# Value matmuls with both halves in one, blocks of equal width, an earlier start, and weight chunks 8 to 15 split by POOL's transfers

## The edit

Six things change. The transposed probabilities' high and low part lie in one tile, pt. In the last passes of batches 1 to 3 one matmul moves both parts (twice 192 columns) where two moved 192 each, and VectorE adds three pieces in two steps. In set 0 the value product is made of three matmuls of 64 output rows each that sum in PSUM, where two made 128 rows, and ScalarE's fetch of the lower half is gone. From batch 1 on, the two blocks of a batch have 288 tokens each, where they had 256 and 320. The cumulated logarithms are made in two pieces, and the first two passes take their rows straight from SBUF. Hidden units 0 and 1 of the first block are made together, by part of x. For weight chunks 8 to 15 the high part is no longer copied by ScalarE: POOL issues a second transfer of the same chunk from DRAM into the fp32r tile. The list of times is set anew.

```diff
+CUM_PARTS = [(0, SPLIT_X), (SPLIT_X, S)]
...
-Shape = namedtuple("Shape", "tiles off q0 q1 kw first groups")
-
-
-def first_shape(q, tiles, off, groups):
-
-    return Shape(tiles, off, 0, q, q, 0, groups)
-
-
-def last_shape(q, tiles, off, groups):
-
-    return Shape(tiles, off, q, S, S, 2 * q, groups)
+Shape = namedtuple("Shape", "tiles off q0 q1 kw first both groups")
+
+
+def first_shape(q, tiles, off, both, groups):
+
+    return Shape(tiles, off, 0, q, q, 0, both, groups)
+
+
+def last_shape(q, tiles, off, both, groups):
+
+    return Shape(tiles, off, q, S, S, 2 * q, both, groups)
+
+
+def extra(shape):
+
+    return shape.q1 - shape.both
...
-    [first_shape(2 * P, (0, 1), (0, P),
+    [first_shape(2 * P, (0, 1), (0, P), 2 * P,
                  [[(0, 0, 0), (1, P, 2 * P)]]),
-     last_shape(2 * P, (2, 3, 4), (0, KEYS[2], KEYS[2] + KEYS[3]),
+     last_shape(2 * P, (2, 3, 4), (0, KEYS[2], KEYS[2] + KEYS[3]), S,
                 [[(0, 2 * P, 0), (3, 3 * P, S - 2 * P)],
                  [(4, 4 * P, P // 2), (1, 2 * P, P)],
                  [(2, 2 * P, 0)]])],
-    [first_shape(3 * P, (0, 1, 2), (0, P, 3 * P),
+    [first_shape(3 * P, (0, 1, 2), (0, P, 3 * P), 3 * P,
                  [[(0, 0, 0)],
                   [(1, P, 0), (2, 2 * P, 2 * P)]]),
-     last_shape(3 * P, (3, 4), (KEYS[2], KEYS[2] + KEYS[3]),
+     last_shape(3 * P, (3, 4), (KEYS[2], KEYS[2] + KEYS[3]), 3 * P,
                 [[(0, 3 * P, 0), (1, 3 * P, S - 3 * P)],
...
+def tokens(T):
+
+    first, middle = (T - 1) // 2 * S, SPLIT_X if T <= 2 else S // 2
+    return (first, first + middle) if T % 2 == 1 else (first + middle, first + S)
...
-SET0_LAST = -1.733
-SET0_EVERY = 2.267
+SET0_LAST = -1.492
+SET0_EVERY = 1.927
 SET1_FIRST = 4.6
 SET1_EVERY = 2.7
 SET_FIRST = -3.277
 SET_EVERY = 3.75
 SET_SLOT = 2.849
 W1_BEFORE = 0.98
-W1_LAG = 0.49
-W1_AHEAD = 3.798
-W1_LATER = 0.438
-W1_LATER_EVERY = 1.471
+W1_LAG = 0.481
+W1_AHEAD = 3.915
+W1_HIGH_AHEAD = 3.915
+W1_LATER = 0.383
+W1_LATER_EVERY = 1.461
 W1_LATER_LAG = 0.904
 ACTIVATE = 0.953
-G_HIGH = 1.405
-G_LOW = 2.198
-SUM = 0.813
-X_LOAD = (6.031, 2.288)
-X_HIGH = (5.651, 1.115)
-X_LOW = (4.4, 0.345)
-X_FIRST = ((-2.162, -2.636), (1.071, 1.118))
...
+G_HIGH = 1.573
+G_LOW = 2.236
+SUM = 0.844
+X_LOAD = (6.031, 1.93)
+X_HIGH = (5.289, 1.198)
+X_LOW = (4.4, 0.316)
+X_FIRST = ((-2.078, -2.551), (1.071, 1.118))
+Y_STORE = 1.192
...
-        steps += [(time, ("w_high", c)), (time + lag, ("w_low", c))]
+        steps += [(time + lag, ("w_low", c))]
+        steps += [(time, ("w_high", c))] if c < W1_FIRST else [(time - W1_HIGH_AHEAD, ("load_high", c))]
         steps += [(time - W1_AHEAD, ("load_w1", c))] if c > 0 else []
...
-                return SPLIT_X if T % 2 == 1 else S - SPLIT_X
+                return tokens(T)[1] - tokens(T)[0]
...
             def load_w1(c):
                 if c >= W_SEMS:
-                    sp.wait_ge(s_whi, c - W_SEMS + 1)
+                    w_low_wait(sp, c - W_SEMS)
                 sp.dma_start(w_raw[:, c, :], w1[c, :, :]).then_inc(s_w[c % W_SEMS], 16)
 
             def load_w2(c):
 
                 sp.wait_ge(s_u, UNITS * NBLK + (HALF + KC if c < HALF else UNITS))
-                sp.wait_ge(s_whi, FC + c - W_SEMS + 1)
+                if c >= W_SEMS:
+                    sp.wait_ge(s_whi, W1_FIRST + c - W_SEMS + 1)
                 sp.dma_start(w_raw[:, c, :], w2[c, :, :]).then_inc(s_w[c % W_SEMS], 16)
...
+            sp.wait_ge(s_rows, 2)
             sp.wait_ge(s_cum_lo, 1)
+            for n in range(2):
+                sp.dma_start(lo[D:D + 2, n, QW:QW + SPLIT_X].bitcast(F32),
+                             cum_parts[n:n + 1, :, 0:SPLIT_X].bitcast(F32)).then_inc(s_cum_in[n], 16)
+            load_w1(0)
+            sp.wait_ge(s_cum_lo, 2)
             sp.dma_start(cum_dram, cum_parts[:, :, :].bitcast(F32)).then_inc(s_cum_st, 16)
-            load_w1(0)
             sp.dma_start(alpha_sb[:, :], alpha).then_inc(s_alpha, 16)
             sp.wait_ge(s_cum_st, 16)
-            sp.wait_ge(s_rows, 2)
-            load_cum(0)
-            load_cum(1)
...
-                    for part in (pt_hi, pt_lo):
-                        last = nc.tensor.matmul(
-                            ps_o[:, n % 2, o0:o0 + w], v_st[:, n % 2, kt, :], part[:, G % 2, at:at + w],
-                            start=(kt == kts[0] and part is pt_hi), stop=(kt == kts[-1] and part is pt_lo))
+                    if n < H:
+                        for v0, part in ((0, 0), (0, 1), (D, 0)):
+                            last = nc.tensor.matmul(ps_o[0:D, n % 2, o0:o0 + w], v_st[:, n % 2, kt, v0:v0 + D],
+                                                    pt[:, G % 2, part, at:at + w],
+                                                    start=(kt == kts[0] and v0 == 0 and part == 0), stop=(kt == kts[-1] and v0 > 0))
+                        continue
+                    if extra(shape) > 0:
+
+                        to = ps_o[:, n % 2, 0:2 * extra(shape)].rearrange("p (a s) -> p a s", a=2)[:, :, o0:o0 + w]
+                        last = nc.tensor.matmul(to, v_st[:, n % 2, kt, :], pt[:, G % 2, :, at:at + w],
+                                                start=kt == kts[0], stop=kt == kts[-1])
+                        continue
+                    for part in range(2):
+                        last = nc.tensor.matmul(ps_o[:, n % 2, o0:o0 + w], v_st[:, n % 2, kt, :], pt[:, G % 2, part, at:at + w],
+                                                start=(kt == kts[0] and part == 0), stop=(kt == kts[-1] and part == 1))
                 last.then_inc(s_pv, 1)
...
+            def first_units(step):
+
+                for i in range(2):
+                    if step == ("hidden", 0, 0):
+                        w_low_wait(pe, i)
+                    for k in range(*X_PARTS[step[2]]):
+                        if i == 0 and k == X_PARTS[step[2]][0]:
+                            pe.wait_ge(s_xlo[step[2]], 1)
+                        for w, x in ((w_hi, x_hi), (w_hi, x_lo), (w_lo, x_hi)):
+                            last = nc.tensor.matmul(unit_bank(1, i), w[:, i, P * k:P * k + P], x[:, k, 0:width(1)],
+                                                    start=(k == 0 and x is x_hi and w is w_hi),
+                                                    stop=(k == KC - 1 and w is w_lo))
+                    if step == ("hidden", 0, 1):
+                        last.then_inc(s_u, 1)
...
+                if what[1:] in ((1, 0, 0), (1, 0, 1)) and kind == "hidden":
+                    first_units((kind, what[2], what[3]))
+                elif kind in ("hidden", "out"):
                     block_step(what[1], (kind, what[2], what[3]), 0 if what[1] == 1 else None)
...
-            act.wait_ge(s_clip, 1)
-            nc.scalar.activation(logf[:, :], f_sb[:, :], ACT.Ln).then_inc(s_log, 1)
+            for part, (c0, c1) in enumerate(CUM_PARTS):
+                act.wait_ge(s_clip, part + 1)
+                nc.scalar.activation(logf[:, c0:c1], f_sb[:, c0:c1], ACT.Ln).then_inc(s_log, 1)
...
                     h, t = n % H, x_head[:, buf, 0:qw]
-                    dve.wait_ge(s_ocopy, n + 1)
-
-                    to = x_raw[D * (h % 2):D * (h % 2) + D, h // 2, 0:qw] if n < H else t
-                    nc.vector.tensor_tensor(to, ps_o[0:D, buf, 0:qw], t, ALU.add).then_inc(s_join, 1)
+                    if n < H:
+
+                        dve.wait_ge(s_pv, groups(n + 1))
+                        nc.vector.tensor_copy(x_raw[D * (h % 2):D * (h % 2) + D, h // 2, 0:qw],
+                                              ps_o[0:D, buf, 0:qw]).then_inc(s_join, 1)
+                        return
+                    dve.wait_ge(s_ocopy, n + 1 - H)
+                    if extra(shape) == 0:
+                        nc.vector.tensor_tensor(t, ps_o[0:D, buf, 0:qw], t, ALU.add).then_inc(s_join, 1)
+                    else:
+                        nc.vector.tensor_tensor(t, ps_o[0:D, buf, 0:qw], t, ALU.add).then_inc(s_sum, 1)
+                        dve.wait_ge(s_sum, sum(extra(shape_of(k)) > 0 for k in range(n + 1)))
+                        nc.vector.tensor_tensor(t, ps_o[0:D, buf, qw:2 * qw], t, ALU.add).then_inc(s_join, 1)
...
             def w_low(c):
-                dve.wait_ge(s_whi, c + 1)
+                if W1_FIRST <= c < FC:
+                    dve.wait_ge(s_w[c % W_SEMS], 16 * (c // W_SEMS + 1))
+                    dve.wait_ge(s_w_cast[c % W_SEMS], 16)
+                else:
+                    dve.wait_ge(s_whi, c + 1 - (FC - W1_FIRST if c >= FC else 0))
                 nc.vector.tensor_tensor(w_lo[:, c % FC, :], w_raw[:, c % FC, :], w_hi[:, c % FC, :].bitcast(F32),
                                         ALU.subtract).then_inc(s_wlo, 1)
...
+            for c0, c1 in CUM_PARTS:
+                nc.vector.tensor_scalar(f_sb[:, c0:c1], f_sb[:, c0:c1], FMIN, 1.0, ALU.max, ALU.min).then_inc(s_clip, 1)
+            for part, (c0, c1) in enumerate(CUM_PARTS):
+                dve.wait_ge(s_log, part + 1)
```

(104 more changed lines are left out.)

## The computation

```python
# q, k, v: (4, 8, 576, 64); f: (4, 8, 576); model width 512, hidden width 2048
scores = scale * np.matmul(q, k.transpose(0, 1, 3, 2))
cum = np.cumsum(np.log(np.clip(f, 0.0001, 1.0)), axis=-1)
decay = cum[:, :, :, None] - cum[:, :, None, :]
scores = np.where(causal, -1000000000.0, scores + decay)
scores = scores - np.max(scores, axis=-1, keepdims=True)
attn = np.exp(scores)
attn = attn / (np.sum(attn, axis=-1, keepdims=True) + 1e-09)
x = np.matmul(attn, v)          # then to (2304, 512)
...
h = x @ w_in                    # layer 1
x = (np.maximum(h, 0.0) + alpha * np.minimum(h, 0.0)) @ w_out
...
h = x @ w_in2                   # layer 2
g = np.where(h >= 1, h, np.where(h <= -1, 0.0, (h + 1) ** 2 / 4))
out = g @ w_out2
```

## The kernel as it stood

| what | value |
|---|---|
| median of 3 runs | 1043.96 us (1043.39 to 1044.11) |
| profiled execution | 1045.08 us, span 1043.3 us |
| busy: PE, PE weight load | 1008.8 us (97%), 926.0 us (89%) |
| busy: DVE, POOL, ACT | 561.7, 556.2, 487.2 us |
| weight matmuls of both layers | chain that ended last: 29 + 29 + 10 + 10% of the span |
| value matmuls (ps_o, L603) | 6% of that chain |
| mean granted TensorE clock | 0.997 |
| HBM read, written | 58.78 MB, 13.78 MB |

### Its profile

One profiled execution on the slowest core, in us unless ns is written; L12 is line 12 of the kernel. 1 busy time (PEld: TensorE's weight loads), 2 busy tenths in 40 slices (PEclk: granted clock), 3 DMA queues, 4 the chain that ended last, 5 costly groups with the idle time before them and its releaser, 6 DMA issues.

```text
span 1043.3 us, 17719 instructions
## 1 busy us (share of the span) xinstructions
PE 1008.8 (97%) x6353; PEld 926.0 (89%) x6353; DVE 561.7 (54%) x1433; ACT 487.2 (47%) x1118; POOL 556.2 (53%) x540
## 2 busy tenths in 40 slices
PE   3589999999999999999999999999999999999998
PEld 2479999999999999999999998888888888888898
DVE  5687765665565566556555346552534425253344
ACT  6767865655665565665555233431313213131222
POOL 5668876676775776776676435722304213231322
PEclk9999999999999999999999999999999999999999
DMA  5552232332232332322321244002001101100010
GB/s 178 188 169 83 79 99 65 88 93 78 71 103 63 90 97 72 111 58 68 111 72 38 70 162 187 1 1 81 1 1 41 40 0 38 42 0 0 20 41 22
DMA packets 41534, 73.58 MB, mean 71 GB/s; under 512 B 4400, under 2 KB 24944, under 8 KB 41456
## 3 DMA queue, kind: packets, MB, share of 16 engines
q1 hardware_dynamic: 41456, 72.57, 22.6%
HBM read 58.78 MB, written 13.78 MB: 70 GB/s over the span
## 4 chain that ended last, share of the span: by engine, by line
PE 93%; DVE 3%; ACT 1%; issue 1%; DMA 0%; POOL 0%; SPq 0%; ACTq 0%; DVEq 0%
PE ps_u L638 29%; PE ps_u L624 29%; PE ps_s L638 10%; PE ps_s L624 10%; PE ps_o L603 6%; PE ps_t L590 5%; PE ps_s L575 3%; PE ps_s L577 3%; DVE w_lo L870 1%; DVE pt_lo L816 1%; DMA w_raw<-w 0%; DVE rden L810 0%; ACT x_head L705 0%; DVE x_raw L823 0%; ACT w_hi L734 0%
## 5 line engine op out<-in xcount | busy, mean ns | idle before, releaser
L956 POOL TENSOR_TENSOR g_lo<-g_tmp,g_hi 128x256 fp32r<-128x256 f32 (+2 forms) x208 | 200.5, 966 | 339.5 <-ACT g_hi L725 339.0
L624 PE MATMUL ps_u<-x_hi,w_hi 128*128 128x256 f32 (+2 forms) x672 | 216.3, 322 | 1.1 <-POOL x_lo L946 0.7
L638 PE MATMUL ps_u<-g_hi,w_hi 128*128 128x256 f32 (+2 forms) x672 | 214.3, 319 | 0.0
L624 PE MATMUL ps_u<-x_hi,w_lo 128*128 128x256 f32 (+2 forms) x672 | 212.7, 317 | 0.0
L624 PE MATMUL ps_u<-x_lo,w_hi 128*128 128x256 f32 (+2 forms) x672 | 212.3, 316 | 0.0
L638 PE MATMUL ps_u<-g_hi,w_lo 128*128 128x256 f32 (+2 forms) x672 | 211.4, 315 | 0.0
L638 PE MATMUL ps_u<-g_lo,w_hi 128*128 128x256 f32 (+2 forms) x672 | 210.5, 313 | 0.0
L730 ACT ACTIVATE g_tmp<-g_tmp,half_col 128x512 f32<-128x512 f32 (+1 forms) x80 | 54.6, 682 | 284.5 <-DVE g_tmp L841 284.5
L939 POOL TENSOR_TENSOR prob<-prob,rden 128x576 f32<-128x576 f32 (+4 forms) x160 | 127.0, 820 | 63.0 <-DVE rden L812 63.0
L725 ACT ACTIVATE g_hi<-g_tmp 128x256 fp32r<-128x256 f32 (+2 forms) x208 | 102.3, 493 | 78.2 <-DVE g_tmp L832 73.1
L624 PEld LDWEIGHTS ps_u<-x_hi,w_hi 128*128 128x128 f32 x672 | 128.0, 190 | 8.6 <-POOL x_lo L946 1.2
(11 more groups left out here) (75 smaller groups left out, 1863.7 us busy)
## 6 DMA issues: line engine op xcount, KB each, us to landing
qk_raw<-qk SPq DMA_DIRECT2D x48, 384.0 KB, 3.4
w_raw<-w SPq DMA_DIRECT2D x32, 512.0 KB, 5.6
v_raw<-v SPq DMA_DIRECT2D x32, 160.0 KB, 2.3
y<-y_sum SPq DMA_DIRECT2D x4, 1024.0 KB, 4.5
qk_raw<-qk SPq DMA_DIRECT2D x8, 448.0 KB, 3.4
x_raw<-y_scratch SPq DMA_DIRECT2D x4, 768.0 KB, 4.5
y_scratch<-y_sum SPq DMA_DIRECT2D x4, 640.0 KB, 4.4
v_raw<-v SPq DMA_DIRECT2D x24, 96.0 KB, 2.0
```

The costliest lines, as they stand in the source:

```text
L624: last = nc.tensor.matmul(unit_bank(T, u), w[:, fc, P * k:P * k + P], x[:, k, 0:n], start=(k == 0 and x is xh and w is w_hi), stop=(k == K ...
L638: last = nc.tensor.matmul(unit_bank(T, u), w[:, fc, DM + P * m:DM + P * m + P], x[:, c, 0:n], start=(c == 0 and w is w_hi and x is gh), st ...
L956: nc.gpsimd.tensor_tensor(gl[:, fc % HALF, 0:w], gt[:, fc % RING, 0:w], gh[:, fc % HALF, 0:w].bitcast(F32), ALU.subtract).then_inc(s_glo, 1)
```

## A guess before measuring

TensorE was taken to bound the kernel from about 80 us on, before that the set-up of pass 0, then ScalarE. Terms of 6, 0, 1.5, 2.5 and 1.5 us sum to 11.5 us, so 1032.5 us, range 1026 to 1040 us.

## On the chip

Faster: a run takes 0.79% less time than it did.

| | before | changed |
|---|---|---|
| median of 7 runs | 1043.96 us (1040.89 to 1044.68) | 1033.95 us (1032.70 to 1038.00) |
| ratio | | 0.9921, 95% interval 0.9900 to 0.9943 |
| span of the profiled execution | 1043.3 us | 1031.8 us |
| end of the first half of block 1 | 103.00 us | 102.43 us |
| end of block 2 | 220.36 us | 219.40 us |

The changed kernel's runs fall in two groups by their mean granted clock: four at 0.997 to 1.000 took 1032.70 to 1033.95 us, three at 0.995 took 1037.70 to 1038.00 us; the profiled execution is one of the first group. "End" of a block or half is here the start of VectorE's last operation on y_sum in it. The granted clock is the share of TensorE's full clock that the chip allowed.

A forecast was written before the change was run, and what follows sets the result against it.

The forecast's parts named there:

- the joined value matmuls: Last passes of batches 1 to 3: fewer, wider value matmuls save 0.25 us a pass, 6 us together.
- blocks of equal width: Blocks of 288 tokens: 288 columns lie on the line between 256 and 320, middle 133 ns, so nothing gained.
- the start: Before chunk 0's high part: weight transfer starts about 1.5 us earlier, score skips a store and load; 1.5 us.
- the eight passes of set 0: Batch 0: each loses a 0.39 us ScalarE fetch, gains 0.2 us of matmuls; ScalarE is the limit; about 2.5 us.
- weight chunks 8 to 15 together with the joined first hidden units: ScalarE loses eight splits of 1.05 us, TensorE partly idle from 70 to 80 us; with interleaved first units 1.5 us.
- the parts before 100 us: Start 1.5 us, batch 0 passes 2.5 us, chunks 8 to 15 with first units 1.5 us: 5.5 us.
- the strongest way to slower: Eight transfers each hold POOL 3.9 us, 31 us, a third hidden; g_lo late, about 1053 us; chance of slower 0.05.

## Looking back

### Why the prediction was right in its sum and wrong in three of its steps

The forecast was 1032.5 us, as a sum of 11.5 us: 6 from the joined value matmuls, nothing from blocks of equal width, 1.5 from the start, 2.5 from the eight passes of set 0 (those ahead of the first block), 1.5 from weight chunks 8 to 15 together with the joined first hidden units. The kernel took 1033.95 us (from 1043.96). The total holds by luck: a term too small and one set to nothing gave 4 us more than forecast, and the parts before 100 us, forecast at 5.5 us, gave 1.0 us in the traces at the end of block 2. **The main cause of the gain is matmul time in the stretch bound by TensorE**: from the end of block 2 to that of block 8 the trace is 10.5 us shorter, of which 7.45 us come back with the value matmuls apart and 2.5 us with the old block widths; 0.5 us is not assigned.

1. *The joined value matmuls save 0.25 us a pass, 6 us.* Right in mechanism, small in size. With them undone in the changed kernel, the three batches take 7.45 us longer, 0.31 us a pass. The matmuls themselves go from 1.08 to 0.81 us a pass. Rows of matmuls of up to 192 columns come to 105 to 111 ns each on average in the chain (four of 192 take 0.42 us; four of 192 with two of 64 take 0.65 us; nine of 128 take 0.98 us), while 384 columns take 175 ns. So two of 192 (216 ns) in one save 41 ns, four times, and two of 64 in one save about 108 ns. The forecast took 105 ns from one stretch and left out what the shorter row gives to the score matmul behind it (0.02 us). The Trainium skill, "TensorE: Matmul & The Clock Gate", section "LDWEIGHTS (loading the stationary operand)", gives a weight load as the number of its columns over 1.2 in ns, which is 107 ns for 128. The trace agrees: in such a row the weight loads start 108 to 112 ns apart, whether 64 or 192 columns follow.

2. *288 tokens lie on the line, so equal widths give nothing.* This step failed. 256 columns take 119.6 ns, 320 take 147.1 ns, the middle is 133.4 ns; 288 take 132.1 to 132.4 ns. A difference of a nanosecond looks like nothing, but a batch has 768 such matmuls: 0.8 to 1.0 us. With the old widths back the trace is 2.5 us longer over the three batches (1.03, 1.03 and 0.45 us; why the third has less is open).

3. *The start gives 1.5 us, since the weight transfer before the first high part starts earlier.* This step failed: it gave nothing. The transfer did come earlier, though by half of what was forecast (the first high part at 10.64 us, before at 11.44), and the first score at 8.20 us, before at 11.08. But the queue issues chunk 1 only behind the store of the cumulated rows, that store now waits for the second piece (8.80 us, where the whole was ready at 7.16), and lands at 11.49 us. Chunk 1's high part starts at 15.15 us, before at 14.46. ScalarE takes it in order, the high parts of a later pass stand behind it, and the first value product ends at 20.83 us in both kernels. I followed one transfer and did not look at the next in the same queue.

4. *Set 0 gives 2.5 us through the fetch that ScalarE loses.* Right in size, with a wrong reason: from the first value product to the last one 27.8 us, before 30.3 us; a pass went from 4.3 to 4.0 us. Six matmuls take 1.21 us where four took 1.10 us, less than the 0.2 us that I had added. But my own figures, a fetch of 0.39 us less 0.2 us, eight times, give 1.5 us and not 2.5. And ScalarE was not the limit of a pass: in the chain of the kernel before, a pass of 4.3 us holds only that 0.39 us of ScalarE and 1.10 us of TensorE, and the rest is nearly all VectorE. The fetch counted since it lay in the chain.

5. *Chunks 8 to 15 and the joined units give 1.5 us.* This step failed in sum. Behind set 0 the changed kernel is 2.8 us ahead, and at the end of the first half of block 1 only 0.6 us: 2.2 us lost. I had looked at TensorE's idle time and clock and at ScalarE's load, and passed over the column that mattered: VectorE was busy 9.91 of 10 us from 70 to 80 us (of which one low part that stood still fills 5.2 us), and is 9.4 to 9.8 from 60 to 90 us in the changed kernel. Relief for ScalarE alone does not empty that column. The granted clock was at the lower of its two levels for 6.8 us of this stretch in both traces; what that cost the kernel before is not shown, but with the value matmuls apart or with the old widths, the same list here and a whole clock, the point came at 101.75 and 101.96 us, 0.5 to 0.7 us before the changed kernel's 102.43. The transfers by POOL are not what lost it: with ScalarE making those high parts the same point comes 2.8 us later. Their issues took 0.6 us each, so the strongest way to slower, each transfer holding POOL for 3.9 us, did not come.

   Two things took part in the loss. With the two first units joined, TensorE has made both when VectorE starts on the first of them, and then waits 3.0 us at 53 us; with the units apart it makes the second in that time, the point comes 1.3 us earlier and the kernel takes 1032.74 us. About 0.7 us of that is the joining itself (the stretch from set 0 to the point takes 52.2 us with the units apart and 52.9 us with them joined and a whole clock); the rest may be the clock, which was at its lower level from 57 us on in the changed kernel's trace. And some of VectorE's operations on SBUF tiles stand still while POOL works: above their shortest times they lose 9.6 us in this stretch, before 6.8 us. With POOL's normalisation cut to 32 columns in eight passes the excess is 5.2 us and the stretch 3.0 us shorter. The shares of the two are not cleanly apart, since a kernel with both undone was not tried, and the shorter normalisation also takes work from POOL. The new list of times is a third candidate: all these kernels have it in this stretch, and it was not tried against the old one, so its share is open.

With only the joined value matmuls, the blocks of equal width and their entries of the list of times put into the kernel before, it took 1035.41 us (ratio 0.9917, interval 0.9900 to 0.9933), the same as the whole change within the interval (0.9921). Start, set 0, joined units and the POOL transfers together are worth 1.0 us in the traces at the end of block 2. At a mean clock of 0.997 or more the whole change is 1 to 3 us faster than these parts alone (1032.70 to 1033.95 against 1035.05 to 1035.76 us), but three of its seven runs, at 0.995, are 2 to 3 us slower.

### What to carry to other kernels

A gain in a stretch that is bound by one engine's own work reaches the end whole, a gain ahead of a stretch that another engine fills is only a lead: follow it to the next engine that is full before it is counted, and see whether that engine works or stands still. A nanosecond a matmul is worth reading when there are thousands; read it from a long row of like ones. When one step of an in-order queue is made earlier, look at the next one behind it.

### What the runs showed of the hardware

- VectorE's subtraction of two SBUF tiles (128x1024) took 1.21 us alone and up to 5.33 us beside a row of POOL operations before, 4.51 us after. It ended 1.1 us after the last POOL operation that it stood behind, in both kernels (in the changed one POOL's next had begun by then). All 128 subtractions with one operand in PSUM (up to 512 columns) stayed at or under 0.69 us, also beside POOL. A small operation of 128x3 on SBUF, with one tile as input, took 2.99 us beside POOL where 0.15 is the shortest; in what mode it ran no trace shows. The Trainium skill, "SBUF — State Buffer", section "Who interferes with whom", says that a VectorE instruction with two SBUF inputs contends with a POOL instruction that reads SBUF, and that one with at most one SBUF input outside the two-port modes does not. The trace agrees for both kinds of subtraction. By the same page, section "SBUF: two separate sides", whichever of the two starts first gets the shared ports for the whole instruction; here the subtraction stood behind four POOL instructions in a row (80.8 to 84.2 us of the changed kernel), and the measurement decides.
- A transfer of 512 KB issued by POOL cost POOL 0.57 to 0.72 us of its own time and 5.3 us to landing, though the DMA share was near full (1.07, 384 GB/s, from 50 to 60 us).
- The mean granted clock of a run was 0.995 in three of seven runs of the changed kernel, in five of ten with the value matmuls apart, in one of four each with the old widths and with ScalarE's copies, and in none of the runs listed with the kernel before. In the first two kernels the median of such runs is 4.4 and 4.8 us above that of the others. Both profiled executions of the main comparison were granted the lower of the two levels (1.2 GHz) for 6.8 us: before in one piece from 75 us on, after TensorE had idled 1.1 and 2.4 us at 68 and 73 us; in the changed kernel in two pieces of 3.4 us, from 57 us on (after 3.0 us of idle time at 53 us) and from 88 us on (after 1.9 us at 85 us). Idle time of that size does not settle it: with the value matmuls apart the profiled execution idled 3.0, 2.0 and 1.9 us at 54, 68 and 85 us and kept its whole clock. When in the 0.995 runs the clock fell is open, since none of them was profiled.
